# The three experts' row tiles 2 to 5 as one-level Strassen products, with the running maximum kept in SBUF, and six slots for the result weights

### What does this kernel compute?

```python
def _moe_ref(x, w1, w2, w3, w_out):             # x: 1536 tokens x 512, w1..w3: 512 x 768, w_out: 768 x 512
    h = np.maximum(np.maximum(x @ w1, x @ w2), x @ w3)
    return (h @ w_out).astype(np.float32)

def _moe2_ref(x, w_in, w_out):                  # w_in: 512 x 2048, w_out: 2048 x 512
    h = x @ w_in
    g = np.where(h > 0.0, h, 1.0 * (np.exp(np.minimum(h, 0.0)) - 1.0))
    return (g @ w_out).astype(np.float32)

def reference(...):
    attn_out = _attn_ref(**attn_kwargs)         # q, k, v: 2 x 8 heads x 768 x 64, hashed attention
    B, H, S, D = attn_out.shape
    x = np.ascontiguousarray(attn_out.transpose(0, 2, 1, 3)).reshape(B * S, H * D)
    x = _moe_ref(x=x, **moe_kwargs)
    return _moe2_ref(x=x, **moe2_kwargs)
```

### What does the change do?

Row tiles 0 and 1 stay as they are, 6 units. Row tiles 2 to 5 become 12 sets: two pairs of row tiles, by three experts, by two batches of 768 tokens. A set multiplies a 512 x 256 block of one expert's weights with 768 tokens by one Strassen level: 7 products of 2 contraction tiles, 42 matmuls of 384 columns. The weights of a set pair are loaded into one buffer (`stage`), summed in place by GpSimd, and split into two slots that alternate. The sums of the tokens are made once, during the classic units. VectorE adds the products to the four result blocks; for the first expert they go to SBUF (`best`), for the second they are compared with it, and for the third the maximum stays in PSUM and is split from there. Five of the eight groups of `w_in` (3 to 7) are now prepared during the projection to `y`, where two were left before, and all four weight tiles of that projection have places of their own. The result weights get six slots in place of three.

```diff
-TILES_W = 3
-UNIT_ORDER = [(0, 0), (1, 0), (0, 1), (0, 2), (1, 1), (1, 2)] + [(m, c) for m in range(2, M1) for c in range(CHUNKS)]
+TILES_W = 6
+CLASSIC = 2
+UNIT_ORDER = [(0, 0), (1, 0), (0, 1), (0, 2), (1, 1), (1, 2)]
+UNITS = len(UNIT_ORDER)
+SETS = (M1 - CLASSIC) // 2 * EXPERTS * B
+BLOCKS_W = SETS // B
...
# SyncE
-            load_experts(2)
+            load_stage(0)
             sp.wait_ge(xl_done, HEADS)
             load_raw(0)
+            load_stage(1)
+            keep(0)
+            sp.wait_ge(f_ready, EXPERTS * UNITS)
             load_raw(1)
+            load_stage(2)
+            load_stage(3)
+            keep(1)
             load_raw(2)
+            load_stage(4)
+            load_stage(5)
             keep(2)
             load_project(0)
             load_project(1)
+            load_project(2)
+            load_project(3)
+            sp.wait_ge(e_p4, SETS)
+            load_raw(3)
+            load_raw(4)
+            load_raw(5)
+            keep(3)
+            load_raw(6)
             keep(4)
             keep(5)
             load_raw(7)
             keep(6)
             load_in(0)
             load_in(1)
+            keep(7)
...
# GpSimd, weights of pair w
+            def stage_add(w):
+                pool.wait_ge(stage_loaded, 64 * (w + 1))
+                wait(pool, ws_lo, 2 * w)
+                add(stage[:, 0:3, :], stage[:, 3:7, :], ws_sum, 4 * w)
+            def stage_low(w):
+                for i, (a, b) in enumerate(((0, 3), (3, 7))):
+                    pool.wait_ge(ws_hi, 2 * w + i + 1)
+                    pool.tensor_tensor(slot_l[w % 2][:, a:b, :], stage[:, a:b, :],
+                                       slot_h[w % 2][:, a:b, :].bitcast(FP32), ALU.subtract).then_inc(ws_lo, 1)
...
# ScalarE
+            for k in range(SETS):
+                if k >= 2 and k % 2 == 0 and k // 2 + 1 < BLOCKS_W:
+                    stage_high(k // 2 + 1, 1)
+                if of_set(k)[1] == 0:
+                    first_best(k)
+                if k + 1 < SETS:
+                    first_copy(k + 1)
+                if of_set(k)[1] == 2:
+                    h_high(k, 0, 0, 0, 0)
+                    h_high(k, 1, 1, 1, 3)
+                    h_high(k, 2, 0, 1, 1)
+                    h_high(k, 3, 1, 0, 2)
+                if k % 2 and (k + 3) // 2 < BLOCKS_W:
+                    stage_high((k + 3) // 2, 0)
...
+            GROUPS_AT = {0: (3,), 1: (4,), 3: (5,), 6: (6,), 8: (7,)}
             for v in range(KD * CHUNKS):
                 act.wait_ge(y_ready, v + 1)
                 act.activation(y[:, m, c * CHUNK:(c + 1) * CHUNK], two[v % 2], ACT.Copy).then_inc(y_done, 1)
+                for g in GROUPS_AT.get(v, ()):
+                    in_high(g)
...
# VectorE
+            def sum_of(k, n, ready, done, bank, other, i, l, out):
+                dve.wait_ge(ready, k + 1)
+                if done is not None:
+                    dve.wait_ge(done, k + 1)
+                if of_set(k)[1] == 0:
+                    dve.tensor_tensor(best(k, i, l), set_bank(k, bank), other, ALU.add).then_inc(m_set, 1)
+                else:
+                    dve.tensor_tensor(set_bank(k, out), set_bank(k, bank), other, ALU.add).then_inc(c_sum, 1)
+                    dve.wait_ge(c_sum, sums_done(k) + n)
+                    larger(k, n, i, l, out)
...
+            for k in range(SETS):
+                last = of_set(k)[1] == 2
+                if of_set(k)[1]:
+                    dve.wait_ge(e_p2, k + 1)
+                    larger(k, 0, 0, 0, 0)
+                sum_of(k, 1, e_p7, five_done, 2, e_five, 1, 1, 3)
+                if last:
+                    h_low(k, 0, 0, 0, 0)
+                sum_of(k, 2, e_p3, six_done, 1, e_six, 0, 1, 1)
+                if last:
+                    h_low(k, 1, 1, 1, 3)
+                if k + 1 < SETS:
+                    five_sum(k + 1)
+                sum_of(k, 3, e_p4, None, 2, e_first[k % 2], 1, 0, 2)
+                if last:
+                    h_low(k, 2, 0, 1, 1)
+                if k + 1 < SETS:
+                    six_sum(k + 1)
+                if last:
+                    h_low(k, 3, 1, 0, 2)
...
# TensorE
+            p1(0)
+            p5(0)
+            p6(0)
+            for k in range(SETS):
+                pe.wait_ge(ws_lo, 2 * (k // 2) + 2)
+                pe.wait_ge(first_done, k + 1)
+                set_product(k, "p2", 0, False).then_inc(e_p2, 1)
+                if k + 1 < SETS:
+                    p1(k + 1)
+                pe.wait_ge(six_done, k + 1)
+                set_product(k, "p7", 2, False).then_inc(e_p7, 1)
+                pe.wait_ge(five_done, k + 1)
+                set_product(k, "p3", 1, False).then_inc(e_p3, 1)
+                if k + 1 < SETS:
+                    p5(k + 1)
+                sum_made(pe, k, 1)
+                set_product(k, "p4", 2, False).then_inc(e_p4, 1)
+                if k + 1 < SETS:
+                    p6(k + 1)
```

More of the change, by code:

```diff
@@ L831 @@
 FIRST_B = M2 - 2
-MIX_AT = [2 * GROUPS + i for i in (2, 3, 4, 5, 7, 8)]
+A11, S1, S2, A12, S3, S4, A22 = range(7)
+SETS = (M1 - CLASSIC) // 2 * EXPERTS * B
+BLOCKS_W = SETS // B
+G_EARLY = 3
+MIX_AT = [2 * GROUPS + i for i in (5, 6, 7, 8, 10, 11)]
 def feed_forward(nc, sems, w1, w2, w3, w_out, w_in, w_out2, out, xh, xl, raw, wh, wl, banks, w_loaded, w_split,
@@ L866, in feed_forward @@
         g_sb = place("g_sb", [P, 2, BLOCK], at_xl + word * 14 * BLOCK)
-        in_raw = [sb(f"in_raw{j}", [P, 4, 2 * P]) for j in range(2)]
+        size7 = word * 14 * P
+        size3, size4 = word * 6 * P, word * 8 * P
+        room = sb("in_room", [P, 2, 4, 2 * P])
+        at_room = at_mix + word * 14 * BLOCK
         in_h = [sb("in_h0", [P, 7, 2 * P], FP32R), place("in_h1", [P, 7, 2 * P], at_e, FP32R)]
-        in_l = [sb("in_l0", [P, 7, 2 * P], FP32R), place("in_l1", [P, 7, 2 * P], at_mix + word * 14 * BLOCK, FP32R)]
@@ new lines, in feed_forward @@
+        temp = {key: place(f"temp{key[0]}{key[1]}", [P, 2, BLOCK], at)[:] for key, at in temp_at.items()}
+        e_first = [place(f"e_first{i}", [P, BLOCK], at_e + i * word * CHUNK)[:] for i in range(2)]
+        e_five = place("e_five", [P, BLOCK], at_e + 2 * word * CHUNK)[:]
+        e_six = place("e_six", [P, BLOCK], at_e + 3 * word * CHUNK)[:]
+        set_banks = [(3, 4, 6, 7), (0, 1, 2, 5)]
+        f_raw = [place(f"f_raw{i}", [P, F1], at_raw + i * word * F1) for i in range(2)]
+        f_at = [at_mix, at_mix + word * F1, at_wh, at_wh + word * F1]
@@ L877, in feed_forward @@
+        f_h = [place(f"f_h{m}", [P, F1], at, FP32R) for m, at in enumerate(f_at)]
+        f_l = [place(f"f_l{m}", [P, F1], at + 2 * word * F1, FP32R) for m, at in enumerate(f_at)]
+        homes = [at + i * 3 * word * DM for i in range(2) for at in (at_raw, at_wh, at_wl)]
         out_raw = [place(f"out_raw{i}", [P, DM], at) for i, at in enumerate(homes)]
@@ L911, in feed_forward @@
         mix_lo_done = sem("mix_lo_done")
-        raw_loaded = [sem(f"raw_loaded{j}") for j in range(2)]
-        in_kept = [sem(f"in_kept{j}") for j in range(2)]
+        raw_loaded = [sem(f"raw_loaded{j}") for j in range(GROUPS)]
+        in_kept = [sem(f"in_kept{j}") for j in range(GROUPS)]
+        x_raw = sem("x_raw")
+        x_sum = sem("x_sum")
+        x_hi = sem("x_hi")
+        x_lo = sem("x_lo")
+        stage_loaded = sem("stage_loaded")
+        ws_sum = sem("ws_sum")
+        ws_hi = sem("ws_hi")
+        ws_lo = sem("ws_lo")
+        e_p1 = sem("e_p1")
+        e_p5 = sem("e_p5")
+        e_p6 = sem("e_p6")
+        e_p2 = sem("e_p2")
+        e_p7 = sem("e_p7")
+        e_p3 = sem("e_p3")
+        e_p4 = sem("e_p4")
+        first_done = sem("first_done")
+        five_done = sem("five_done")
+        six_done = sem("six_done")
+        m11_copied = sem("m11_copied")
+        m_set = sem("m_set")
+        c_sum = sem("c_sum")
+        m_max = sem("m_max")
+        h_max = sem("h_max")
+        h_hi = sem("h_hi")
+        h_lo = sem("h_lo")
         in_loaded = [sem(f"in_loaded{j}") for j in range(2)]
@@ L954, in block, with x_block, tokens, of_set @@
             return y[:, 2 * kt + k0:2 * kt + k1, p * S + l * BLOCK:p * S + (l + 1) * BLOCK]
+        def x_block(x, b, kt, l):
+            part = x[:, (b * KD + 2 * kt) * S:(b * KD + 2 * kt + 2) * S].rearrange("p (t n) -> p t n", n=S)
+            return part[:, :, l * BLOCK:(l + 1) * BLOCK]
+        def tokens(b, idx):
+            at = {0: (0, 0), 1: (1, 0), 2: (1, 1), 3: (0, 1)}
+            if idx in at:
+                return [x_block(x, b, *at[idx]) for x in (xh, xl)]
+            return [new_x[b, idx, i] for i in range(2)]
+        TEMP_OF = {4: "12", 5: "22", 6: "11", 3: "21"}
+        SUM_AT = {(0, 4): 1, (0, 5): 2, (0, 6): 3, (0, 3): 4, (1, 4): 5, (1, 5): 6, (1, 6): 7, (1, 3): 8}
+        LOW_AT = {(0, 4): 1, (0, 5): 2, (0, 6): 3, (1, 4): 4, (1, 5): 5, (0, 3): 6, (1, 6): 7, (1, 3): 8}
+        LATE = ((0, 3), (1, 6), (1, 3))
+        def of_set(k):
```

(237 more changed lines are left out.)

214 lines of the change are left out of this document (136 added, 78 removed).

### What does the profiler show before the change?

The page is one execution under the profiler, slowest core; times in us unless marked ns, Lnnn a source line. Parts: engine busy times, 40 slices in busy tenths (PEclk is TensorE's granted clock), DMA queues, the critical chain, the costliest instruction groups (busy, mean ns, idle before and its releaser), DMA issues.

```text
span 729.1 us, 10328 instructions
## 1 busy us (share of the span) xinstructions
PE 707.8 (97%) x3565; PEld 626.3 (86%) x3565; DVE 411.7 (56%) x699; ACT 438.0 (60%) x887; POOL 385.2 (53%) x345
## 2 busy tenths in 40 slices
PE   6899999999999999999999999999999999999998
PEld 5689999999999878888888888899998789998886
DVE  5767989889988874332223210555556835555510
ACT  4389999999999983133222222566666635666632
POOL 6267888888888894157646432021222642122253
PEclk9799999999999999999999999999999999999999
DMA  7566365663654010347455426056466644645152
GB/s 152 124 141 138 74 150 114 136 139 74 150 153 106 1 43 1 102 136 204 137 173 199 161 101 247 4 184 245 161 230 214 190 132 161 243 178 212 59 146 100
DMA packets 71068, 102.33 MB, mean 140 GB/s; under 512 B 29528, under 2 KB 52776, under 8 KB 71016
## 3 DMA queue, kind: packets, MB, share of 16 engines
q1 hardware_dynamic: 69160, 101.27, 47.6%
q10 hardware_dynamic: 1856, 0.40, 0.3%
HBM read 65.02 MB, written 17.83 MB: 114 GB/s over the span
## 4 chain that ended last, share of the span: by engine, by line
PE 81%; ACT 9%; POOL 4%; issue 3%; DVE 3%; DMA 1%; SPq 0%; ACTq 0%; POOLq 0%; DVEq 0%
PE banks L786 14%; PE banks L787 14%; PE banks L788 14%; PE banks L1461 6%; PE banks L1460 6%; PE banks L1459 6%; PE banks L693 3%; PE banks L695 3%; PE banks L694 3%; ACT probs L399 3%; PE banks L664 3%; PE banks L678 3%; PE banks L679 3%; POOL p_lo L333 2%; ACT p_hi L400 2%
## 5 line engine op out<-in xcount | busy, mean ns | idle before, releaser
L333 POOL TENSOR_TENSOR p_lo<-probs,p_hi 128x384 fp32r<-128x384 f32 x192 | 199.9, 1058 | 50.3 <-ACT p_hi L400 49.7
L1111 POOL TENSOR_TENSOR out_l<-out_raw,out_h 128x512 fp32r<-128x512 f32 x60 | 79.6, 1342 | 187.6 <-ACT out_h L1191 187.6
L535 DVE TENSOR_REDUCE half_max<-banks 128x1 f32<-128x384 f32 x192 | 99.8, 548 | 29.0 <-PE banks L664 27.8
L399 ACT ACTIVATE probs<-banks 128x384 f32<-128x384 f32 x192 | 95.1, 495 | 24.6 <-PE banks L679 18.3
L400 ACT ACTIVATE p_hi<-banks 128x384 fp32r<-128x384 f32 x192 | 94.9, 494 | 0.0
L786 PE MATMUL banks<-xh,wh 128*128 128x512 f32 x216 | 84.2, 390 | 0.2 <-DVE total L606 0.2
L787 PE MATMUL banks<-xl,wh 128*128 128x512 f32 x216 | 84.1, 389 | 0.0
L788 PE MATMUL banks<-xh,wl 128*128 128x512 f32 x216 | 84.1, 389 | 0.0
L786 PE MATMUL banks<-mix_hi,in_h 128*128 128x384 f32 x224 | 76.4, 341 | 0.2
L788 PE MATMUL banks<-mix_hi,in_l 128*128 128x384 f32 x224 | 75.2, 336 | 0.0
L787 PE MATMUL banks<-mix_lo,in_h 128*128 128x384 f32 x224 | 75.1, 335 | 0.0
(11 more groups left out here) (161 smaller groups left out, 1683.8 us busy)
## 6 DMA issues: line engine op xcount, KB each, us to landing
out_raw<-in_moe_w_out SPq DMA_DIRECT2D x60, 256.0 KB, 2.7
in_h<-kept_in SPq DMA_DIRECT2D x16, 896.0 KB, 4.6
in_l<-kept_in SPq DMA_DIRECT2D x16, 896.0 KB, 6.4
operands<-wh SPq DMA_DIRECT2D x36, 384.0 KB, 7.0
raw<-in_moe_w SPq DMA_DIRECT2D x18, 256.0 KB, 5.0
in_raw<-in_moe_w_in SPq DMA_DIRECT2D x16, 256.0 KB, 7.0
kept_in<-in_h SPq DMA_DIRECT2D x4, 896.0 KB, 3.7
kept_in<-in_l SPq DMA_DIRECT2D x4, 896.0 KB, 6.6
```

Source lines behind the costliest of these rows:

```text
L333: pool.tensor_tensor(p_lo[:, at, :], probs[:, step % RING, :], p_hi[:, at, :].bitcast(FP32), ALU.subtract).then_inc(pl_done, 1)
L399: act.activation(probs[:, step % RING, :], scores, ACT.Exp, scale=SCALE)
L535: dve.tensor_reduce(half_max[:, m % 2, n // 2, n % 2:n % 2 + 1], bank[:, 0:HALF], AX.X, ALU.max).then_inc(mx_read, 1)
L1111: pool.tensor_tensor(out_l[r % TILES_W][:], out_raw[r % TILES_W][:], out_h[r % TILES_W][:].bitcast(FP32), ALU.subtract).then_inc(out_lo, 1)
```

### How fast was the old version?

| | before |
|---|---|
| median of 3 runs | 729.23 us (728.96 to 730.01) |
| profiled execution | 730.9 us, span 729.1 us |
| PE busy | 707.8 us (97%), 3565 matmuls |
| DVE busy | 411.7 us (56%) |
| ACT busy | 438.0 us (60%) |
| POOL busy | 385.2 us (53%) |
| chain that ended last | PE 81%, ACT 9%, POOL 4%, DVE 3%, issue 3% |

### What was expected?

The prediction took TensorE to bound the kernel where the change acts. From 729.2 us it took 9.4 and 1.5 us of gains and added waits of 1.5, 0.5, 2 and 2 us: 724.3 us, range 718.5 to 730.5 us.

### Faster or slower?

The edit cost 2.0% of the run time.

The changed kernel takes 743.31 us (median of 6 runs), beside 729.92 us for the kernel before (median of 6) measured alongside: ratio 1.0196, 95% interval 1.0181 to 1.0211. It is slower by about 13.4 us, where 724.3 us was predicted. The profiled execution has a span of 741.1 us against 729.1 us.

The account below looks back on a forecast made before the run.

Parts of the forecast that it names:

- The saving on TensorE: In the sets: 432 matmuls removed (97.6 us) against 504 smaller ones added (88.2 us), giving back 9.4 us, all on the path.
- The step from units to sets: Between the last unit and first set: 0.5 us lost, as ScalarE must split weights before copying the first product.
- VectorE in the third expert's sets: Four sets with 13 VectorE operations each, 7.3 us against 7.35 us of matmuls: 1.5 us of new waits.
- The projection: ScalarE stands behind GpSimd's sums for five groups before copying the next y bank: 2 us of stalls.
- The start of the last stage: First weights can be read back only once group 6 has been written out: 2 us of stalls.
- strongest way to a slower kernel: ScalarE blocked in the projection plus late read-back cost 12 us instead of 4; kernel ends near 732 us.
- Six slots: Last stage: removes at most the 2.0 us TensorE waits for low parts of result weights; 1.5 us counted.

### Why was the prediction wrong?

The main cause: the preparation that one Strassen level needs fell on places where TensorE waits for it. TensorE's saving in the sets is real, 9.5 us. Against it, the token sums on VectorE (sums and differences of blocks of tokens, which a Strassen product multiplies in place of plain blocks) cost 10.0 us at the step from units to sets (733.31 us with them left out, 743.31 with them), and the preparation of five `w_in` groups beside the projection costs 12.6 us (730.73 us without it). With both left out the kernel took 720.57 us against 730.36 us for the kernel before measured alongside. Of the 19.0 us between the predicted 724.3 and the measured 743.31, about 9.5 are the token sums (10.0 for 0.5 counted) and 8.6 the preparation of `w_in` (12.6 for 4).

- **The saving on TensorE: right.** Predicted were 9.4 us, from the count of matmuls and the pace of each size. With the token sums left out the sets took 88.1 us for 97.6 us, and the steady sets ran at 0.173 us.
- **The step from units to sets: the step that failed.** The prediction set 0.5 us, for ScalarE's splits ahead of the first copy, and gave no term at all to the token sums: 24 VectorE operations of 768 elements, five or six between two units, and three at the start of the sets. Alone one takes 0.96 us, and a unit leaves room for that and hardly more: where GpSimd only wrote, VectorE waited for TensorE only 1.4 us in all from the start of these sums to the last unit. Beside GpSimd's reads of SBUF four of them in the units, and one in the first set, took 2.5 to 3.2 us each. VectorE fell behind, and since a unit's maximum stands behind them in its order, it had not caught up by the last unit: that maximum started at 332.15 us, where TensorE had finished the unit at about 325.5. Measured: TensorE waited 1.6 us in the units and 6.5 us at the first set, and behind the second wait stood a stretch at a granted clock of 0.50 (16 matmuls recorded in 5 us at 335.5 us). With GpSimd's operations there replaced by memsets, and every token sum kept, the kernel took 734.48 us, 8.8 us less. So most of this loss comes from GpSimd's reading work beside the sums, not from the amount of work on VectorE; the memsets are also shorter than what they replace (0.96 us for 3.11 us on the same tile), so the run gives that effect as a whole. The Trainium skill, SBUF — State Buffer, section "Who interferes with whom", says that a VectorE instruction with two SBUF inputs contends with a GpSimd instruction that reads SBUF and not with one that only writes; it calls the shared ports an exclusive lock and says that the order of issue decides which of the two blocks. The traces agree: a sum took 3.15 us when it started at 311.12, behind a GpSimd subtraction that ran from 310.34 to 313.45, and 0.91 us beside a memset.
- **VectorE in the third expert's sets: too dear.** The prediction counted 1.5 us for 13 operations in a set of 7.35 us. They took the 0.56 us each that was expected, and TensorE waited for them 0.5 us in all, once, in the last set.
- **The projection: right mechanism, wrong size. The start of the last stage: another wait than the one predicted.** The prediction had GpSimd's sums hold up ScalarE and so the `y` copies, and a late read-back of the first `w_in` weights in the last stage, at 2 us each. Together they measured 12.6 us: 56.5 us for 48.9 in the projection, 261.8 us for 256.7 in the last stage. It had named 12 us for both as its strongest way to a slower kernel, and that price came about. What the sizing lacked were GpSimd blocking VectorE again (a `y` difference of 2.74 us for 0.55), and the last group's write to DRAM, behind which SyncE held the loads of the result weights: TensorE stood 5.45 us because these came late, and not the read-back of `w_in`. Issuing two of their loads 7 us earlier brought only 1.7 us; the DMA engines were then busy for 0.97 of the time with that write and the read-back, which is the likely reason and was not tested alone.
- **The clock: not in the prediction.** Behind the waits of 6.5, 2.6 and 5.5 us the trace shows matmuls at half pace (0.32 us for 0.173 us at 384 columns) and a granted clock of 0.50, the lower of its two levels (1.2 GHz), for 3 to 5 us each; between 491.2 and 494.1 us it is 9 recorded matmuls at 0.50. Behind the wait of 1.8 us it stayed at 1.00, and in the run with two result loads issued early it did so behind one of 2.5 us too. The Trainium skill, TensorE: Matmul & The Clock Gate, section "Part 1: The HAM clock gate", has 1.2 GHz for an idle and 2.4 GHz for a busy array; the trace agrees in that it shows these two levels and no other in the stretches named here.
- **Six slots: less than counted.** 1.5 us were predicted. TensorE's 2.0 us of waiting for the low parts are gone from the traces, but with the five groups left out the last stage took 256.7 us for 257.1, and 1.3 us of waits on VectorE's sums stand there instead. No run changed the slots alone.

### What carries over to other kernels?

When a change trades matmuls for sums, price every sum it adds at its own size, in the stretch and on the engine where it runs, and look at what stands behind it in that engine's order; the matmul count was exact here and decided nothing. Before VectorE work with two SBUF inputs is put beside GpSimd work, count some of it at the duration it has with GpSimd reading: here 5 of 24 operations took 2.6 to 3.3 times as long as alone, which was enough. An earlier issue alone may mend little of a late load while other transfers fill the DMA engines: here 7.1 us earlier brought the data 2.6 us earlier.

### What did the runs show of the hardware?

A VectorE sum of 768 elements from SBUF took 0.96 us alone, 3.15 to 3.17 us beside GpSimd's subtractions, and 0.91 us beside GpSimd's memsets. Waits can cost more than their length: with the 6.5 us wait came a stretch of about 5 us at half the granted clock, in which 16 matmuls were recorded where 29 fit at 0.173 us, an estimated 2.2 us more (5.0 - 16 x 0.173).
